# Transposed attention output, expert transfers written out tile by tile, and a first router with its gate matrix as the stationary operand

## What was changed

- The output Y is computed transposed: V and the state Z are stationary (48 columns) and P and QT move (96 columns). Even heads come out on partitions 0 to 47, odd heads on 64 to 111, a pair of heads on the same PSUM columns. ScalarE copies it to YT in two instructions.
- Logits: the gate matrix (8 columns, zero on the unused partitions) is stationary, YT moves, in four matmuls for the four pairs of heads. The 8x96 result is copied to LT, and every second step two of them are turned to 96x8.
- The rows of x are four transposes of YT (96 columns, 112 partitions), copied without the gaps to xrow, which is then stored; a step's store is issued one step later than before.
- GpSimd's transfers of both expert layers are written out for each tile with fixed index columns; the copies of indices, the small noise tile and the semaphore increments ahead of each transfer are gone.

```diff
+    HP = H // 2
+    ODD = 64
+    YR = ODD + D
...
-        xT = room_sq[:, 0:DM * C // 128].rearrange("p (k c) -> p k c", c=C)
-        Zt, Zd = [room_sq[0:W2, DM * C // 128 + i * DM:DM * C // 128 + (i + 1) * DM].rearrange("p (h d) -> p h d", d=D)
-                  for i in range(2)]
+        Zt, Zd = [room_sq[0:W2, i * DM:(i + 1) * DM].rearrange("p (h d) -> p h d", d=D) for i in range(2)]
+        YT = [room_sq[:, 2 * DM:2 * DM + HP * C].rearrange("p (h c) -> p h c", c=C),
+              GT_room[:].rearrange("p a b -> p (a b)")[:, 0:HP * C].rearrange("p (h c) -> p h c", c=C)]
...
-            sp.dma_start(wg[:], w_gate.rearrange("(k p) e -> p k e", p=128)).then_inc(s_wg, 16)
+            def load_gate():
+                w_v = w_gate.rearrange("(p o d) e -> o d p e", o=2, d=D)
+                sp.wait_ge(s_wz, 1)
+                for o in range(2):
+                    sp.dma_start(wg[ODD * o:ODD * o + D], w_v[o]).then_inc(s_wg, 16)

             def store(u, n):
                 g, (c, bl) = u * STEPS + n, chunk_of(n)
-                sp.wait_ge(s_yf, g + 1)
+                sp.wait_ge(s_tf, rows_out(u, n))
                 sp.dma_start(x_v[(u * UB + bl) * NC + c], xrow[:, g % 2]).then_inc(s_xo[g % 2], 16)
...
                 def rows_of_x(n):
                     nonlocal ring
+                    g = u * STEPS + n
                     act.wait_ge(s_t, ring + 1)
-                    act.activation(xT.rearrange("p a b -> p (a b)"), T[ring % BANKS][:, 0:3 * C], ACT.Copy).then_inc(s_tf, 1)
+                    if g >= 2:
+                        act.wait_ge(s_xo[g % 2], 16 * (g // 2))
+                    act.activation(xrow[:, g % 2].rearrange("t (p o d) -> t p o d", o=2, d=D),
+                                   T[ring % BANKS][0:C, :].rearrange("t (p o x) -> t p o x", p=HP, o=2)[:, :, :, 0:D],
+                                   ACT.Copy).then_inc(s_tf, 1)
                     ring += 1

+                def gate_columns(n):
+                    nonlocal ring
+                    act.wait_ge(s_t, ring + 1)
+                    act.activation(LT[:, n % 2], T[ring % BANKS][0:NE, 0:C], ACT.Copy).then_inc(s_tf, 1)
+                    ring += 1
                 def gate_rows(n):
                     nonlocal ring
-                    c, bl = chunk_of(n)
+                    c = chunk_of(n)[0]
                     act.wait_ge(s_t, ring + 1)
-                    act.activation(L[:, (u * UB + bl) * NC + c, :], T[ring % BANKS][0:C, 0:NE], ACT.Copy).then_inc(s_tf, 1)
+                    act.activation(L[:, u * UB * NC:(u + 1) * UB * NC, :].rearrange("t (b c) e -> t b c e", b=UB)[:, :, c, :],
+                                   T[ring % BANKS][0:C, 0:UB * NE].rearrange("t (b e) -> t b e", b=UB),
+                                   ACT.Copy).then_inc(s_tf, 1)
                     ring += 1

+                def rows_out_of(m):
+                    if m >= UB and m % UB == 0:
+                        gate_rows(m - UB)
+                    gate_columns(m)
+                    rows_of_x(m)
+                act.wait_ge(s_z0, u + 1)
                 for n in range(STEPS):
                     g = u * STEPS + n
                     act.wait_ge(s_y, g + 1)
-                    if g >= 2:
-                        act.wait_ge(s_xo[g % 2], 16 * (g // 2))
-                    act.activation(xrow[:, g % 2], Y[0:C, 0:DM], ACT.Copy).then_inc(s_yf, 1)
-                    if n >= 2:
-                        gate_rows(n - 2)
+                    for o in range(2):
+                        at = slice(ODD * o, ODD * o + D)
+                        last = act.activation(YT[g % 2][at], Y[at, 0:HP * C].rearrange("p (h c) -> p h c", c=C), ACT.Copy)
+                    last.then_inc(s_yf, 1)
                     if n:
-                        rows_of_x(n - 1)
+                        rows_out_of(n - 1)
                     if u + 1 < NU:
                         for i in norms_at(n):
                             squares(u + 1, i)
                             root(u + 1, i)
-                gate_rows(STEPS - 2)
-                rows_of_x(STEPS - 1)
-                gate_rows(STEPS - 1)
+                rows_out_of(STEPS - 1)
+                gate_rows(STEPS - UB)
...
+                dve.wait_ge(s_sc, NST * (u + 1))
+                for buf in YT:
+                    dve.memset(buf, 0.0)
                 dve.memset(Z[:], 0.0).then_inc(s_z0, 1)
...
-                def outputs_and_states(n):
+                def outputs(n):
                     g, (c, bl) = u * STEPS + n, chunk_of(n)
                     pe.wait_ge(s_v[g % 2], 16 * (g // 2 + 1))
                     if g:
@@ -645,12 +688,16 @@
                     for h in range(H):
                         if h % HG == 0:
                             pe.wait_ge(s_p, 2 * g + 1 + h // HG)
-                        pe.matmul(Y[0:C, h * D:(h + 1) * D], P[:, h // HG, h % HG, :], V[:, g % 2, h, :],
-                                  start=True, stop=False)
-                        last = pe.matmul(Y[0:C, h * D:(h + 1) * D], QT[:, column(n, h), :], Z[:, bl, h, :],
-                                         start=False, stop=True)
+                        p, o = divmod(h, 2)
+                        to = Y[ODD * o:ODD * o + D, p * C:(p + 1) * C]
+                        pe.matmul(to, V[:, g % 2, h, :], P[:, h // HG, h % HG, :], start=True, stop=False)
+                        last = pe.matmul(to, Z[:, bl, h, :], QT[:, column(n, h), :], start=False, stop=True)
                     last.then_inc(s_y, 1)
+                def states_of(n):
+                    g = u * STEPS + n
                     if n >= STATE_STEPS:
+                        pe.wait_ge(s_sum, states(u, STATE_STEPS - 1))
                         pe.nop().then_inc(s_x, 1)
                         return
                     pe.wait_ge(s_kn, 16 * states(u, n))
@@ -666,35 +713,50 @@
                     g = u * STEPS + n
                     t = bank()
                     pe.wait_ge(s_yf, g + 1)
-                    for i in range(3):
-                        last = pe.transpose(t[:, i * C:(i + 1) * C], xrow[:, g % 2, i * 128:(i + 1) * 128], ident[0:C, 0:C])
+                    for p in range(HP):
+                        last = pe.transpose(t[0:C, p * 128:p * 128 + YR], YT[g % 2][0:YR, p, :], ident[0:YR, 0:YR])
                     last.then_inc(s_t, 1)

-                def logits(at):
+                def logits(n):
+                    g = u * STEPS + n
+                    t = bank()
+                    pe.wait_ge(s_yf, g + 1)
+                    for p in range(HP):
+                        last = pe.matmul(t[0:NE, 0:C], wg[0:YR, p, :], YT[g % 2][0:YR, p, :],
+                                         start=(p == 0), stop=(p == HP - 1))
+                    last.then_inc(s_t, 1)
+                def logits_turned(at):
                     t = bank()
                     pe.wait_ge(s_tf, at)
-                    for i in range(3):
-                        last = pe.matmul(t[0:C, 0:NE], xT[:, i, :], wg[:, i, :], start=(i == 0), stop=(i == 2))
+                    for i in range(UB):
+                        last = pe.transpose(t[0:C, i * NE:(i + 1) * NE], LT[:, i], ident[0:NE, 0:NE])
                     last.then_inc(s_t, 1)

-                rows = {}
+                def logits_of(m):
+                    if m >= UB and m % UB == 0:
+                        logits_turned(rows_out(u, m - 1) - 1)
+                    logits(m)
                 if u == 0:
-                    pe.wait_ge(s_wg, 16)
+                    pe.wait_ge(s_wg, 32)
                 pe.wait_ge(s_z0, u + 1)
                 pe.wait_ge(s_tf, ring)
                 scores(0)
                 for n in range(STEPS):
                     if n + 1 < STEPS:
                         scores(n + 1)
-                    if n >= 2:
-                        logits(rows[n - 2])
-                    outputs_and_states(n)
+                    outputs(n)
+                    if n:
+                        logits_of(n - 1)
+                    states_of(n)
                     if n:
                         rows_transposed(n - 1)
-                        rows[n - 1] = ring
-                logits(rows[STEPS - 2])
+                logits_of(STEPS - 1)
                 rows_transposed(STEPS - 1)
-                logits(ring)
+                logits_turned(rows_out(u, STEPS - 1) - 1)
...
-            def settle():
-                g.sem_inc(s_settle, 1)
+            def at_rows(t):
+                return bass.IndirectOffsetOnAxis(ap=idx[:, t:t + 1], axis=0)

             def gather(t):
-                g.tensor_copy(ixg[:], idx[:, bass.ds(t, 1)]).then_inc(s_ixg, 1)
-                g.wait_ge(s_ixg, t + 1)
-                settle()
-                g.indirect_dma_start(out=xg[:], out_offset=None, in_=x_in,
-                                     in_offset=bass.IndirectOffsetOnAxis(ap=ixg[:], axis=0),
+                if t:
+                    g.wait_ge(s_tx, t)
```

(99 more changed lines are left out.)

## What the kernel has to compute

```python
# attention: B, H, S, D = 4, 8, 768, 48
for t in range(S):
    state_re, state_im = a[t] * (state_re, state_im)     # complex decay, then
    state_re += outer(k[t], v[t])
    y[:, :, t] = einsum('bhd,bhde->bhe', q[:, :, t], state_re)
x = y.transpose(0, 2, 1, 3).reshape(3072, 384)
# first expert layer: 8 experts, hidden 1024, one expert per row
logits = x @ w_gate + modality_bias[modality_id]
out[rows of e] = gate_w * (relu(x @ w1[e]) @ w2[e])
# second expert layer: noisy logits, two experts per row, results added
out[rows of e] += top2_w[k] * (relu(x @ w1[e]) @ w2[e])
```

## Where the time went without the edit

| what | value |
|---|---|
| median of 3 (lowest, highest) | 1685.45 us (1682.73, 1686.42) |
| the profiled execution, and its span | 1680.12 us, 1678.3 us |
| PE, DVE, ACT, POOL busy | 79%, 47%, 26%, 37% |

### Profiler output for the unedited kernel

How to read it: one execution, slowest core, us unless ns; L and a number is a source line. 1 busy time by engine, 2 the same in 40 slices (tenths; PEclk the granted TensorE clock), 3 DMA queues, 4 the chain that set the end, 5 groups by cost and what they waited for, 6 DMA issues and landing times. The chain is left out here.

```text
span 1678.3 us, 27803 instructions
## 1 busy us (share of the span) xinstructions
PE 1327.6 (79%) x7697; PEld 1214.5 (72%) x7698; DVE 794.2 (47%) x1325; ACT 429.6 (26%) x819; POOL 614.8 (37%) x1011
## 2 busy tenths in 40 slices
PE   0005789975799965799999983579999999999997
PEld 0004689963799954689999973468788787888996
DVE  7989477989422236442222242972424424242221
ACT  3007312017200022222233322322222222222221
POOL 2768312778300000343333321043434434343332
PEclk9999855558855555899999987789999999999999
DMA  6002463212372230211111022412232331311110
GB/s 229 0 0 85 131 222 71 56 38 78 126 238 68 70 108 26 90 38 38 31 38 38 25 78 79 150 35 92 94 134 59 118 126 50 126 50 60 53 47 6
DMA packets 105782, 134.40 MB, mean 80 GB/s; under 512 B 60630, under 2 KB 82861, under 8 KB 105216
## 3 DMA queue, kind: packets, MB, share of 16 engines
q1 hardware_dynamic: 90208, 95.83, 18.1%
q0 software_dynamic: 15520, 37.89, 7.2%
HBM read 100.66 MB, written 35.78 MB: 81 GB/s over the span
## 5 line engine op out<-in xcount | busy, mean ns | idle before, releaser
L1040 PE MATMUL G<-WH,hH 128*128 x688 | 240.2, 349 | 25.3 <-issue 15.3
L1024 PE MATMUL G<-WH,xH 128*128 x516 | 217.1, 421 | 27.1 <-DVE xL L1388 9.8
L1040 PE MATMUL G<-WH,hL 128*128 x688 | 232.7, 338 | 0.0
L1040 PE MATMUL G<-WLr,hH 128*128 x688 | 232.7, 338 | 0.0
L1024 PE MATMUL G<-WLr,xH 128*128 x516 | 208.3, 404 | 0.0
L1024 PE MATMUL G<-WH,xL 128*128 x516 | 207.9, 403 | 0.0
L1129 ACT ACTIVATE hH<-TH 128x512 fp32r<-128x512 f32 x172 | 93.5, 596 | 375.4 <-PE TH L1049 375.4
L1134 ACT ACTIVATE room<-G 128x512 f32<-128x512 f32 x172 | 102.8, 598 | 294.6 <-PE G L1024 294.6
L1388 DVE TENSOR_TENSOR xL<-TX,xH 128x384 fp32r<-128x384 f32 x86 | 47.9, 557 | 253.9 <-ACT xH L1124 252.3
L1040 PEld LDWEIGHTS G<-WH,hH 128*128 128x128 f32 x688 | 129.3, 188 | 31.2 <-issue 31.1
L1024 PEld LDWEIGHTS G<-WH,xH 128*128 128x128 f32 x516 | 100.1, 194 | 50.7 <-issue 30.0
(11 more groups left out here) (235 smaller groups left out, 2418.2 us busy)
## 6 DMA issues: line engine op xcount, KB each, us to landing
WL<-in_moe_w_dram SPq DMA_DIRECT2D x26, 1536.0 KB, 6.8
k_scaled<-stage SPq DMA_DIRECT2D x32, 288.0 KB, 2.1
KN<-k_scaled SPq DMA_DIRECT2D x28, 288.0 KB, 3.7
WL<-in_a_re_dram SPq DMA_DIRECT2D x16, 288.0 KB, 5.2
WL<-in_a_im_dram SPq DMA_DIRECT2D x16, 288.0 KB, 5.8
WL<-in_q_dram SPq DMA_DIRECT2D x2, 2304.0 KB, 11.2
WL<-in_k_dram SPq DMA_DIRECT2D x2, 2304.0 KB, 13.6
V<-in_v_dram SPq DMA_DIRECT2D x32, 144.0 KB, 3.7
```

Of the source, the lines that this page charges most:

```text
L1024: m = pe.matmul(G1[j][:], x[:, k * 128:(k + 1) * 128], w[:, bass.ds(slot, 1), at], start=(n == 0), stop=(n == 3 * KD - 1))
L1040: m = pe.matmul(G2[:, 0:DM], x[:, k * 128:(k + 1) * 128], w[:, bass.ds(slot, 1), at], start=(n == 0), stop=(n == 3 * KF - 1))
```

## Forecast, written ahead of the run

The prediction took TensorE as the bound in the 16 steps of each half; -36 (output overlap) + 27 (added work) + 4 (last store, clears, second copy) - 13 (second expert layer) = -18 us, or 1667 us, range 1585 to 1706 us.

## Timing with the edit

The edit saved 2.4% of the run time.

| kernel | median (lowest to highest) | ratio to the kernel before, 95% interval |
|---|---|---|
| before | 1685.2 us (1682.73 to 1686.42) | |
| after | 1645.43 us (1637.71 to 1649.34) | 0.976 [0.9723, 0.9797] |

The change makes the kernel 40 us faster. The profiled execution of after took 1645.81 us (span 1643.9), that of before 1680.12 us (span 1678.3). The next table cuts both spans at the first matmul of each stage. The differences sum to -34.6 us; what follows the last matmul is 0.2 us longer, which gives the 34.4 us between the spans.

The account below looks back on a forecast made before the run.

Parts of the forecast that it names:

- the mechanism: Second expert layer: a tile that waits for transfers loses an index copy and its 0.90 us wait, 1.2 us in all.
- The number of tiles: Second expert layer: ten to twelve tiles wait for transfers and gain, 13 us together.
- The first failed term: Second expert layer: 1.2 us gained in each tile that waits for transfers, 13 us over ten to twelve tiles.
- The delay itself: Second expert layer: an index copy and its 0.90 us wait, 1.2 us in a tile that waits for transfers.
- The first layer: First expert layer: it keeps TensorE full and gains nothing.
- the second failed term: Attention steps: outputs overlap only where a head pair meets, about 7 of 32 slots, 1.1 us a step, 36 us.
- The added work: Attention steps: router +0.4 us, transposes +0.3 us, turning +0.15 us; 0.85 us a step, 27 us in all.
- this step: Attention steps: TensorE is the bound in both halves, so 1.1 us a step gives 36 us in 32 steps.
- the case that streaming 96 columns instead of 48 keeps the clock at 2.4 GHz: Attention steps: clock might stay up, second half's steps lose some 70 us, 1590 us; one chance in four.
- The forecast's case for a slower kernel: Attention steps: column halves do not overlap and the clock stays low; +27 + 4 - 13 gives 1703 us; slower 0.30.

## Looking back

### Why the prediction was right in its direction and too small

The kernel went from 1685.2 to 1645.4 us, ratio 0.976 [0.9723, 0.9797]. The forecast was faster by 18 us, to 1667 us, within 1585 to 1706 us. The direction and the range held; the size was missed by more than half. In the traces the expert layers gained 22.1 us where 13 were forecast, and the attention phase 12.4 us where 5 were.

**Main cause, the experts: index copies ahead of GpSimd's transfers.** The second layer's tiles went from 568.1 to 549.0 us, the largest part of the gain. With only the copies of each tile's indices and their waits put back, and everything still written out, they took 567.6 us and the kernel 1665.0 us, 0.9906 [0.9876, 0.9936] of the kernel before instead of 0.976. With the new expert code alone and the old attention the kernel took 1662.2 us against 1679.4 us (0.9901 [0.9879, 0.9924]). The copy (0.2 us) and the wait behind it (0.9 us) stood ahead of the read of the sum and again ahead of the gather, and made gathered rows late for TensorE's transposes. The slow tiles lie around the times where VectorE subtracts to split the next expert's weights: before, 10 reads of the sum that were issued beside such a subtraction of 3.36 us took 3.4 us each instead of 1.0 and stood in five groups of slow tiles, and the copies came on top of that. 22 of 54 tiles exceeded 10 us before, 10 after.

The forecast had the mechanism and took 1.2 us in ten to twelve tiles, 13 us; it was 19 us. The number of tiles was right, as 12 fewer were slow. The first failed term is the price of a slow tile: the time above 9.63 us in slow tiles fell from 32.5 to 12.4 us, 1.7 us for each of the 12. The delay itself was as forecast, but by luck: the read of the sum starts only 0.5 us earlier, as its wait for the scatter grew, and the gather's own copy and wait, which the forecast left out, gave 0.7 to 0.8 us more. What it did not have is the idle time of up to 1.5 us that TensorE showed ahead of the second product, mostly after such a late arrival: 15.3 us in all before, 13.5 us with the copies back, none listed after. Its cause was not separated. The first layer, forecast to gain nothing, gained 2.9 us; no run shows by what.

**The outputs overlap fully, not only where a pair meets.** This is the second failed term. The forecast had 7 of 32 output instructions overlap, 1.1 us a step. Measured at the 0.50 clock were 2.76 us instead of 5.14 us, 2.4 us a step. With the same shapes, but all heads in the lower half of the array's columns, the outputs took 5.28 us, so neither the shorter weight load nor the new order did it. The Trainium skill, page "TensorEngine Tiling (Array Packing)", section "Key Properties", says that different tiles can load weights and multiply in parallel, and its "Theoretical Speedup" gives up to 2 times for 64 columns or fewer; this trace agrees, with 5.28 us against 2.76 us.

**The added work was sized well.** The forecast was 0.85 us a step. The router went from 0.87 to 1.38 us (+0.5), the transposes from 0.50 to 0.74 (+0.2), the turning takes 0.25 us every second step. At the 0.50 clock the second half's step fell from 11.63 us to 10.17 and 10.43 us in turn, 1.3 us.

**Half of the steps could not use it.** The forecast took TensorE as the bound in both halves and multiplied its saving by all 32 steps; this step failed. In the first half VectorE, GpSimd and ScalarE prepare the next decays, in a loop that passes through the masked scores. In the kernel after it reads, in the timeline of these engines:

```profile
256.90 3.75 DVE L520 RECIPROCAL stage<-stage 128x576 f32<-128x576 f32 x1
...
263.88 1.01 DVE L595 TENSOR_TENSOR P<-S,mask 96x384 f32<-96x384 f32 x2
264.82 0.54 DVE L605 TENSOR_TENSOR X<-W,Z 96x384 f32<-96x384 f32 x1
...
265.44 0.84 POOL L365 TENSOR_TENSOR sq<-X,Gd 96x384 f32<-96x384 f32 x1 [9.78 <-DVE X L605]
266.24 1.39 POOL L357 TENSOR_TENSOR stage<-stage 128x576 f32<-128x576 f32 x1
...
267.67 0.68 ACT L423 ACTIVATE stage<-stage 128x576 f32<-128x576 f32 x1 [3.01 <-POOL stage L357]
```

Each line starts as the one above, or a row left out, ends, and none waits for a matmul: the square root of 255.69 comes again at 267.67, 11.98 us later, before the change too (254.08 and 266.05, 11.97 us). TensorE's own step had been 11.63 us, so it looked full (49.88 of 50 us) while another loop, 0.35 us longer, set the pace. With the reciprocal of that loop turned into a copy these steps fell to 10.2 to 10.4 us with the change and to 11.6 us without it. The four steps behind them, which have no such reciprocal, took 11.0 to 11.9 us against 11.6 before: TensorE waits there for VectorE's masked scores, 5.5 us in all, and did not before. So the first half's stage moved by +1.2 us, and the attention gain is the second half's 14.4 us. Three steps there wait for V, 8.5 us in all against 2.3 us before, while the expert weights arrive (13.8, 12.9 and 12.8 us against 11.6, 14.1 and 11.7 before).

The two errors on the attention phase went opposite ways. The full overlap in all 32 steps, with the forecast's own price for the added work, would have been 1.5 us a step, near 50 us; that the forecast of the phase came within 8 us of 12.4 us is in part luck.

**The clock rose for moments only, and can rise for longer.** The forecast gave one chance in four to the case that streaming 96 columns instead of 48 keeps the clock at 2.4 GHz. In the trace of the whole change it stayed at 0.50 in nearly all of these steps (50.00 of 50 us busy), with 1.00 in 3 us from 330 us on. But the same attention code, with the old expert code behind it, ran at 1.00 for 20 us of the second half, where its outputs took 1.5 us and a step 7.1 us, and its four executions with the higher mean clock were the fastest. With the outputs confined to one column half, so that they stream one behind the other for 5.3 us, the clock was 0.95 in 40 us of steps, a step took 7.1 to 7.3 us, and the kernel 1626.4 us, 0.968 [0.9648, 0.9712] of before, below the whole change's 0.976 [0.9723, 0.9797]. So the overlap gives 2.4 us a step at the low clock, and this kernel without it does better at the high one. Of the 24 rises in the steps of these two traces 21 came behind a step's outputs, or outputs and router, which stream 96 columns, and three behind transposes and scores; before the change, with 48 columns streaming in the outputs, no rise came once a half's first steps were over. Why it rose so much more often with one column half, by the longer streaming or by the one PSUM bank less that this kernel has in its ring, stays open.

The forecast's case for a slower kernel, no overlap and the low clock for 1703 us, did not come: the halves overlapped, and in the kernel without the overlap the clock was not low.

### What to carry to other kernels

Before multiplying a saving by a number of steps, look for a second loop that is only a little shorter or longer than the busy engine's: the start-to-start time of an operation on another engine (here a square root, 11.98 us apart) beside the sum of TensorE's work (11.63 us). The busy share did not show it: TensorE was busy 49.88 of 50 us and still not what set the pace. A small copy with a wait ahead of each indirect transfer is a latency on the chain of transfers; if the index column can be given as it stands, it goes away. Placing outputs of 48 columns alternately in both halves of the array nearly doubled their rate at a given clock (2.76 us against 5.28 us), but read the granted clock of the stage on both sides, since it was worth as much here (7.1 us a step at 1.00 without the overlap, 10.3 us at 0.50 with it).

### What the runs showed of the hardware that was not expected

- Two column halves of the array work side by side even where each half has several instructions in a row: 32 instructions with 48 stationary and 96 moving columns took 2.76 us in alternating halves and 5.28 us in one half, both at the 1.2 GHz level. At the 2.4 GHz level, in the attention part with the old expert code, they took 1.5 us.
- TensorE's busy time says nothing of its clock: 50.00 of 50 us busy at 0.50 in the change's steps, 38.96 of 40 us busy at 0.95 in the kernel with all outputs in one half. The Trainium skill, page "TensorE: Matmul & The Clock Gate", section "What's actually happening", says that the array is throttled by default and that activity releases the throttle; here the busy share of the records, 50.00 of 50 us at the low level, did not show which of the two it would be.
- The same attention code drew different clocks from run to run: with the old expert code ten executions took 1655.8 to 1674.6 us, the shorter ones at the higher mean clock.
- A wait of GpSimd on its own copy of 128 indices took 0.8 to 0.9 us behind a copy of 0.2 us.
- GpSimd's issue of an indirect transfer took 3.3 to 3.6 us instead of 1.0 us beside VectorE's subtraction of 3.36 us. In the second layer before the change 12 of 165 issues took over 2 us; each overlapped such a subtraction and ended 0.9 us after it, and the three shorter ones that met a subtraction had begun before it.
